# Gate columns spread on the chip, query tables and half of the key decay made by ScalarE, and a new deal of the gate dot products

## The edit

The gate's columns no longer come as one broadcast load of 2 MB. Three small loads put the eight rows of the gate on partitions 0, 64 and 96 of a cleared tile; VectorE splits them into three bf16 parts (five operations); GpSimd makes a selection tile; eight matmuls with the selection spread one column each over 128 partitions into two PSUM banks in turn, in the first two chunks, and ScalarE and VectorE copy four each to SBUF. Of the five query tables only the first is loaded; ScalarE makes the others, each from the one before it. The decay of keys of heads 4 to 7 goes from GpSimd to ScalarE (four operations of 128x64 a chunk). GpSimd's products go from 3, 2, 2, 2, 2, 3 to 3, 2, 3, 2, 3, 2 over a sequence. ScalarE's dots of chunk 22 come behind its row copy of chunk 23. VectorE's two casts of constants come in chunk 2, the loads are in another order, the mask is loaded in halves, and the filler matmuls at the start of chunks 0 and 1 are 10 in place of 20.

```diff
-            return 3 if n % NCH in (0, NCH - 1) else 2
+            return 3 if n % NCH in (0, 2, 4) else 2
...
             load_qk(0)
-            e.dma_start(mask[:], c_mask.rearrange("p (a b) -> p a b", a=2)).then_inc(ld_mask, 16)
+            w.wait_ge(raw_clear, 1)
+            for at_row in (0, 64, 96):
+                e.dma_start(gate_raw[at_row:at_row + E, :], gate_c.rearrange("(e d) -> e d", e=E)).then_inc(ld_gate, 16)
+            e.dma_start(small[:], c_small).then_inc(ld_const, 16)
+            for half in range(2):
+                e.dma_start(mask[:, half], c_mask.rearrange("p (a b) -> p a b", a=2)[:, half]).then_inc(ld_mask[half], 16)
             load_qk(1)
             load_kv(0)
-            e.dma_start(ktab[:], c_ktab.rearrange("p (a b) -> p a b", a=NCH)).then_inc(ld_const, 16)
-            e.dma_start(small[:], c_small).then_inc(ld_const, 16)
-            e.dma_start(gate_rows[:], gate).then_inc(ld_const, 16)
-            load_qtab(1)
+            e.dma_start(ktab[:], c_ktab.rearrange("p (a b) -> p a b", a=NCH)).then_inc(ld_ktab, 16)
+            e.dma_start(qtab[:, 1], c_qtab.rearrange("p (c a b) -> p c a b", c=NCH, a=NPAIR)[:, 1]).then_inc(ld_qtab, 16)
...
-                if n == 0:
-                    e.dma_start(gate_cols[:].rearrange("p e d -> p (e d)"), gate_c.partition_broadcast(P)).then_inc(ld_gate, 16)
...
+                if n == 1:
+                    w.wait_ge(gate_by_act, E // 2)
+                if n == 2:
+                    w.wait_ge(gate_by_dve, E // 2)
...
                 if c < NCH - 1:
                     w.wait_ge(decayed, decays_upto(n))
+                    w.wait_ge(keys_by_act, (H - KEY_ACT) * states_upto(n))
...
+            def spread_gate(x):
+
+                w.wait_ge(pick_made, 1)
+                w.wait_ge(part_made, 5)
+                if x >= 2:
+                    w.wait_ge((gate_by_act, gate_by_dve)[x % 2], x // 2)
+                e.matmul(psum[:, Y_BANKS[1 + x % 2], :], gate_pick[:, x, :], gate_parts[:], start=True, stop=True).then_inc(gate_spread, 1)
...
                     scores(n)
                     if n < 2:
-                        keep_busy(20, Y_BANKS[2])
+                        keep_busy(10, Y_BANKS[2])
+                    if n == 2:
+                        for x in range(E // 2, E):
+                            spread_gate(x)
                 if 1 <= n <= NT:
                     outputs(n - 1)
+                    if n == 1:
+                        for x in range(E // 2):
+                            spread_gate(x)
...
+            def next_table(c):
...
+                for a in range(NPAIR):
+                    e.activation(qtab[:, c, a, :], qtab[:, c - 1, a, :], ACT.Copy,
+                                 scale=per_chunk[:, a:a + 1]).then_inc(qtab_made, 1)
...
+            def decay_keys(n):
...
+                for h in range(KEY_ACT, H):
+                    e.activation(kdec[:, n % 2, h, :], k[:, h, :], ACT.Copy,
+                                 scale=ktab[:, c, h:h + 1]).then_inc(keys_by_act, 1)
...
+            decay_keys(0)
+            next_table(2)
             for n in range(NT + 3):
                 if 1 <= n <= NT:
                     keep_rows(n - 1)
+                if n == 1:
+                    for x in range(0, E, 2):
+                        w.wait_ge(gate_spread, x + 1)
+                        e.copy(gate_cols[:, x, :], psum[:, Y_BANKS[1], :]).then_inc(gate_by_act, 1)
+                if 1 <= n < NT and n % NCH < NCH - 1:
+                    decay_keys(n)
+                if 1 <= n <= NCH - 3:
+                    next_table(n + 2)
...
                     if m == NT - 1:
-                        w.wait_ge(ld_const, 48)
+
+                        keep_dots(m - 1)
                         e.mul(minus[:], ident, -1.0).then_inc(negated, 1)
...
-                elif 2 <= n < NT + 2:
...
+                elif 0 <= m < NT - 2:
+                    keep_dots(m)
...
-            w.wait_ge(ld_const, 48)
-            e.tensor_copy(before[:], small[:, at["before"][0]:at["before"][1]])
-            e.tensor_copy(lane[:], small[:, at["lane"][0]:at["lane"][1]]).then_inc(tabs_set, 1)
+
+            w.wait_ge(ld_gate, 48)
+            e.tensor_copy(gate_parts[:], gate_raw).then_inc(part_made, 1)
...
+            e.tensor_tensor(gate_rest, gate_raw, gate_parts[:], ALU.subtract).then_inc(part_made, 1)
...
+                if n == 1:
+                    for x in range(1, E, 2):
+                        w.wait_ge(gate_spread, x + 1)
+                        e.tensor_copy(gate_cols[:, x, :], psum[:, Y_BANKS[2], :]).then_inc(gate_by_dve, 1)
...
-                        e.tensor_tensor(kdec[:, n % 2], k.rearrange("p (h d) -> p h d", h=H),
-                                        ktab[:, c, :].unsqueeze(2).to_broadcast([P, H, Dh]), ALU.mult).then_inc(decayed, 1)
+                        e.tensor_tensor(kdec[:, n % 2, 0:KEY_ACT], k.rearrange("p (h d) -> p h d", h=H)[:, 0:KEY_ACT],
+                                        ktab[:, c, 0:KEY_ACT].unsqueeze(2).to_broadcast([P, KEY_ACT, Dh]),
+                                        ALU.mult).then_inc(decayed, 1)
```

More of the change, by code:

```diff
@@ L47, in tables @@
     n_tile = B * n_chunk
+    per_chunk = np.repeat(gamma ** P, Dh).reshape(n_pair, 2 * Dh).T
     small = {
+        "per_chunk": per_chunk,
+        "spread": (i[:, None] % 64 == np.arange(E)).astype(float) + (i[:, None] == 96 + np.arange(E)),
         "ident": np.eye(P),
@@ L170, in build @@
         GATE_ON_PE = (0, 1, NT - 1)
-        ld_mask = sem("ld_mask")
+        KEY_ACT = 4
+        ld_mask = [sem(f"ld_mask{i}") for i in range(2)]
+        ld_ktab = sem("ld_ktab")
         ld_const = sem("ld_const")
         ld_gate = sem("ld_gate")
-        ld_qtab = [sem(f"ld_qtab{c}") for c in range(NCH)]
+        ld_qtab = sem("ld_qtab")
         ld_qk = [sem(f"ld_qk{i}") for i in range(RING)]
@@ L185, in build @@
         ones_set = sem("ones_set")
+        raw_clear = sem("raw_clear")
+        pick_made = sem("pick_made")
+        part_made = sem("part_made")
+        gate_spread = sem("gate_spread")
+        gate_by_act = sem("gate_by_act")
+        gate_by_dve = sem("gate_by_dve")
         tabs_set = sem("tabs_set")
         state_clear = sem("state_clear")
+        qtab_made = sem("qtab_made")
         decayed = sem("decayed")
+        keys_by_act = sem("keys_by_act")
         scored = sem("scored")
@@ L249, in build @@
         ident = small[:, at["ident"][0]:at["ident"][1]]
+        spread = small[:, at["spread"][0]:at["spread"][1]]
+        per_chunk = small[:, at["per_chunk"][0]:at["per_chunk"][1]]
         prefer = small[:, at["prefer"][0]:at["prefer"][1]]
@@ L273, in build @@
         product = sbuf(attn, "product", [P, 2, D])
+        gate_raw, gate_rest = unused[:, 0], unused[:, 1]
+        gate_parts = sbuf(attn, "gate_parts", [P, D], BF16)
+        gate_pick = sbuf(attn, "gate_pick", [P, E, P], BF16)
         attn.close()
@@ L498, in load_kv @@
                 e.dma_start(chunk[:, n % RING, CH // 2:CH], qkv[n, :, CH // 2:CH]).then_inc(ld_kv[n % RING], 16)
-            def load_qtab(c):
-                e.dma_start(qtab[:, c], c_qtab.rearrange("p (c a b) -> p c a b", c=NCH, a=NPAIR)[:, c]).then_inc(ld_qtab[c], 16)
             load_qk(0)
-            e.dma_start(mask[:], c_mask.rearrange("p (a b) -> p a b", a=2)).then_inc(ld_mask, 16)
+            w.wait_ge(raw_clear, 1)
[4 more added lines that the diff above has]
+                e.dma_start(mask[:, half], c_mask.rearrange("p (a b) -> p a b", a=2)[:, half]).then_inc(ld_mask[half], 16)
             load_qk(1)
             load_kv(0)
-            e.dma_start(ktab[:], c_ktab.rearrange("p (a b) -> p a b", a=NCH)).then_inc(ld_const, 16)
-            e.dma_start(small[:], c_small).then_inc(ld_const, 16)
-            e.dma_start(gate_rows[:], gate).then_inc(ld_const, 16)
-            load_qtab(1)
+            e.dma_start(ktab[:], c_ktab.rearrange("p (a b) -> p a b", a=NCH)).then_inc(ld_ktab, 16)
+            e.dma_start(qtab[:, 1], c_qtab.rearrange("p (c a b) -> p c a b", c=NCH, a=NPAIR)[:, 1]).then_inc(ld_qtab, 16)
             load_kv(1)
             load_qk(2)
-            load_qtab(2)
+            e.dma_start(gate_rows[:], gate).then_inc(ld_const, 16)
             load_kv(2)
@@ L525, in sync_program @@
                     load_kv(n + RING - 1)
-                    if n + RING - 1 < NCH:
-                        load_qtab(n + RING - 1)
                 elif n < NT:
                     load_raw(n - (NT - RING + 1), w_mlp[FM - 1 - (n - (NT - RING + 1))])
-                if n == 0:
-                    e.dma_start(gate_cols[:].rearrange("p e d -> p (e d)"), gate_c.partition_broadcast(P)).then_inc(ld_gate, 16)
             for n in range(RING - 1, KEPT):
@@ L610, in gate_turn @@
                 w.wait_ge(row_out, n + 1)
-                w.wait_ge(ld_const, 48)
+                w.wait_ge(ld_const, 32)
                 for k in range(KD):
@@ L842, in keep_low, with keep_dots @@
```

(64 more changed lines are left out.)

## The program it belongs to

```python
B, H, S, Dh = 4, 8, 768, 64
for t in range(S):
    state = gamma[None, :, None, None] * state + np.einsum('bhd,bhe->bhde', k[:, :, t], v[:, :, t])
    y[:, :, t] = scale * np.einsum('bhd,bhde->bhe', q[:, :, t], state)
x = y.transpose(0, 2, 1, 3).reshape(3072, 512)

logits = x @ w_gate                     # (3072, 8)
# all (token, expert) pairs in falling order of logit; a token goes to the first
# expert that still has room (384 tokens each)
h = np.maximum(x[mask] @ w1[e], 0.0)    # per expert e, 512 -> 1024
out[mask] = h @ w2[e]                   # 1024 -> 512

h = x @ w_in                            # 512 -> 2048
g = np.maximum(h, 0.0) + np.log1p(np.exp(-np.abs(h)))
return g @ w_out
```

## Baseline

| what | value |
|---|---|
| time, median of 3 runs | 1033.5 us (1032.92 to 1038.46) |
| time of the profiled execution | 1034.78 us |
| its span in the profile | 1032.8 us |
| TensorE busy over the span | 97% |
| VectorE busy over the span | 71% |
| ScalarE busy over the span | 50% |
| GpSimd busy over the span | 15% |
| GpSimd busy from 60 to 120 us | 60 of 60 us |
| VectorE busy from 40 to 120 us | 80 of 80 us |
| ScalarE busy from 60 to 120 us | 36.0 of 60 us |

### One profiled run, no edit

How to read it: one execution, slowest core, us unless ns; L and a number is a source line. 1 busy time by engine, 2 the same in 40 slices (tenths; PEclk the granted TensorE clock), 3 DMA queues, 4 the chain that set the end, 5 groups by cost and what they waited for, 6 DMA issues and landing times.

```text
span 1032.8 us, 17048 instructions
## 1 busy us (share of the span) xinstructions
PE 1005.2 (97%) x6145; PEld 902.7 (87%) x6145; DVE 731.1 (71%) x2509; ACT 517.3 (50%) x1052; POOL 159.3 (15%) x146
## 2 busy tenths in 40 slices
PE   8999888899999999999999999999999999999997
PEld 7999844788889889988998889988998999989996
DVE  2899978887788778877887788778877643454321
ACT  1466555435463546354635463546354645453543
POOL 3799901100010002000200010001000110011001
PEclk9999989999999999999999999999999999999999
DMA  9888624510142014201430133013401350033000
GB/s 353 299 285 278 230 88 143 194 42 1 64 147 76 1 62 133 92 1 62 123 102 1 62 115 110 1 62 95 131 1 62 98 161 28 1 112 114 1 1 31
DMA packets 30276, 102.31 MB, mean 99 GB/s; under 512 B 3952, under 2 KB 4080, under 8 KB 30064
## 3 DMA queue, kind: packets, MB, share of 16 engines
q1 hardware_dynamic: 26352, 88.63, 26.0%
q0 software_dynamic: 3840, 12.59, 3.7%
HBM read 88.62 MB, written 12.58 MB: 98 GB/s over the span
## 4 chain that ended last, share of the span: by engine, by line
PE 83%; POOL 7%; DVE 5%; DMA 2%; issue 2%; ACT 1%; SPq 0%; POOLq 0%; DVEq 0%
PE psum L726 26%; PE psum L728 25%; PE psum L727 25%; POOL product L1294 4%; POOL kdec L1284 1%; POOL qdec L1280 1%; PE psum L588 1%; PE psum L719 1%; DMA rows_io<-x_rows,tok 1%; PE psum L657 1%; DMA gate_rows<-gate 1%; PE psum L646 1%; PE psum L574 1%; DVE hits L1014 1%; PE psum L604 1%
## 5 line engine op out<-in xcount | busy, mean ns | idle before, releaser
L1226 DVE SCALAR_TENSOR_TENSOR soft<-psum,soft 128x384 f32<-128x384 f32 x128 | 71.2, 556 | 129.1 <-ACT soft L907 128.6
L726 PE MATMUL psum<-mT_hi,kept 128*128 128x384 f32 x416 | 145.5, 350 | 0.0
L728 PE MATMUL psum<-mT_hi,kept 128*128 128x384 f32 x416 | 140.1, 337 | 0.0
L727 PE MATMUL psum<-mT_lo,kept 128*128 128x384 f32 x416 | 139.9, 336 | 0.0
L903 ACT ACTIVATE soft<-psum 128x384 f32<-128x384 f32 x128 | 63.0, 492 | 132.9 <-PE psum L728 132.9
L728 PE MATMUL psum<-kept,a_lo 128*128 128x512 f32 x312 | 123.6, 396 | 0.0
L727 PE MATMUL psum<-kept,a_hi 128*128 128x512 f32 x312 | 123.1, 394 | 0.0
L726 PE MATMUL psum<-kept,a_hi 128*128 128x512 f32 x312 | 122.0, 391 | 0.0
L1307 POOL DMA_INDIRECT rows_io<-x_rows,tok x24 | 25.2, 1051 | 577.0 <-DVE tok L1192 572.1
L913 ACT CAST a_hi<-soft 128x384 fp32r<-128x384 f32 x128 | 65.7, 513 | 92.8 <-DVE soft L1226 92.8
L726 PE MATMUL psum<-xT_hi,wa_hi 128*128 128x384 f32 x256 | 89.7, 350 | 0.4 <-DVE xT_lo L1199 0.4
(11 more groups left out here) (159 smaller groups left out, 2271.3 us busy)
## 6 DMA issues: line engine op xcount, KB each, us to landing
w_raw<-w_expert SPq DMA_DIRECT2D x64, 512.0 KB, 3.6
chunk<-qkv SPq DMA_DIRECT2D x48, 512.0 KB, 6.1
w_raw<-w_mlp SPq DMA_DIRECT2D x37, 512.0 KB, 3.5
x_rows<-row SPq DMA_DIRECT2D x24, 256.0 KB, 2.9
gate_cols<-gate_c SPq DMA_DIRECT2D x1, 2048.0 KB, 16.9
qtab<-c_qtab SPq DMA_DIRECT2D x5, 256.0 KB, 10.0
mask<-c_mask SPq DMA_DIRECT2D x1, 512.0 KB, 5.5
rows_io<-x_rows,tok POOLq DMA_INDIRECT x24, 3.5
```

What stands on the lines that cost most here:

```text
L726: e.matmul(o, lh, rh, start=start, stop=False, skip_group_check=True)
L727: e.matmul(o, lh, rl, start=False, stop=False, skip_group_check=True)
L728: return e.matmul(o, ll, rh, start=False, stop=stop, skip_group_check=True)
L1226: e.scalar_tensor_tensor(out=q, in0=psum[:, work_bank(("step", s)), 0:CAP], scalar=0.0, in1=q, op0=ALU.max, op1=ALU.add).then_inc(soft_don ...
```

## Timing with the edit

The kernel now needs 0.87% more time.

The changed kernel takes 1044.26 us (median of 4 runs, 1040.9 to 1045.35), the kernel before 1033.55 us (4 runs, 1032.92 to 1038.46). The ratio is 1.0087, with a 95% interval of 1.0054 to 1.0121: slower by about 0.9%, where 0.2% faster was forecast. The profiled execution of the changed kernel took 1045.35 us, its span 1043.6 us, 10.8 us above the span before.

A forecast was written before the change was run, and what follows sets the result against it. VectorE and GpSimd were taken to bound the attention stage, VectorE the slower after the change. Some 2 us gained steadily, 1.5 lost at the start and 1.5 gained at the end were summed to 2 to 3: 1031 us, range 1026 to 1036.

The forecast's parts named there:

- The first value matmuls were to start 2.5 us sooner: Start of attention stage: first value matmuls, at 12.87 us before, about 2.5 us sooner without VectorE's wait for three constant loads.
- The spread was to cost about 4 us between the first two chunks: Between the first two chunks: eight matmuls and eight copies, TensorE waiting for copies in two banks, about 4 us lost.
- The net start: Start of the attention stage: first value matmuls sooner against the spread of the gate columns, net 1.5 us lost.
- The steady stretch was to gain some 2 us by VectorE's dots: Three saturated sequences: one VectorE dot in 46 operations goes, about 0.6 us a sequence, VectorE then slower than GpSimd; some 2 us.
- The end was to gain 1.5 us: End of attention stage: ScalarE's row copy no longer behind GpSimd's last products, but three products instead of two remain; 1.5 us gained.
- ScalarE was to have room, with a loss of 0.5 us in each of 17 chunks as the way to a slower kernel: Some 57 decays fit 28.3 us idle; slower way: state copies and buffers delayed, ending near 1040 us; slower 0.11.

## Looking back

### Why the prediction was wrong

The forecast was 1031 us; it was 1044.26, on the other side and outside the range of 1026 to 1036. The forecast's three terms, 2 us gained in the steady stretch, 1.5 lost at the start and 1.5 gained at the end, add up to 2, not to 2 to 3. The main cause of the loss is the spread of the gate columns at the start. With the columns loaded by one broadcast again, and all the rest as changed, the kernel took 1032.79 us (0.9981 of the kernel before, 0.9955 to 1.0007); with the spread put alone into the kernel before it took 1042.25 us (1.0068, 1.0046 to 1.0091).

- *The first value matmuls were to start 2.5 us sooner.* This step failed worst. They started at 14.65 us in place of 12.87, and the first chunk's finished row came 2.5 us late. The forecast removed VectorE's wait for the constants and asked for no other. But TensorE's program has the scores of chunk 1 ahead of the values of chunk 0, and the new order of loads put the second chunk's queries behind the small gate loads, the constants and the masks: its scores began at 11.59 us, at 7.95 before. With the broadcast load again, and so without the gate loads ahead, they began at 8.89 and the first values at 11.95: even then 0.9 us sooner, not 2.5. And GpSimd's selection tile, ahead of the first decayed keys, waits for a semaphore that counts two loads, the small constants and the gate's rows, and the change moved the first forward and the second back: eight other loads stand between the two. The tile began at 16.29 us, the keys at 17.39. With TensorE at full clock, fillers in its gaps and the logits copied first, it had 3.4 us to wait for those keys. With the spread alone in the kernel before, and so the old order of loads, the tile came at 12.59 us and did not delay TensorE; there the first row was late by the constants and the clock.
- *The spread was to cost about 4 us between the first two chunks.* This was right: from the row of chunk 0 to that of chunk 1 it took 5.5 us before, 9.6 in the changed kernel, in the kernel before with the spread alone, and with fillers in the gaps at full clock: 4.1 us more. Each matmul waits for the copy of the one before it in its bank, and ScalarE first keeps the state and the row. The net start was forecast at 1.5 us lost; the second chunk's row came 6.6 us late, and the first step accounts for the difference.
- *The steady stretch was to gain some 2 us by VectorE's dots.* Right in direction, a little large: 1.4 us over the last 18 chunks, at an unchanged 0.61 us for each of VectorE's operations. The five other kernels with the new deal took 82.6 to 82.7 us there in place of 84.0. That VectorE and not GpSimd sets the pace there was not tested apart.
- *The end was to gain 1.5 us.* It lost 0.7. Chunk 22 has three products now, the third needs a buffer that ScalarE frees only after the transposed row, and its sum, two casts and the copy of the last logits follow one another on ScalarE. The forecast named the three products, but not the third one's wait for its buffer and what follows it on ScalarE.
- *ScalarE was to have room, with a loss of 0.5 us in each of 17 chunks as the way to a slower kernel.* The room was there: 58 decays left 14.5 of 28.3 us idle. The harm came in two chunks only, from the order and not from the load: the copy of the gate logits stood behind decays and tables, and TensorE waited 1.36 and 0.69 us for its bank. With those copies first, chunks 3 and 4 took 6.15 and 5.65 us in place of 9.2 each, and the kernel 1041.22 us; the fall of 3.0 us in the median would hold these 2 us of waits, though it is not clear of noise. The same two waits stand in the profile of the kernel with the broadcast load, whose median is 1032.79 us, so they alone do not make the change a loss.
- *The clock was no term of the sum.* In the profiled run 4.4 us of the loss were matmuls at 1.2 GHz in chunks 3 and 4, after gaps of 1.36 and 0.69 us. How much of the median loss this is stays rough. The mean granted clock was 0.982 to 0.991 in the 18 runs of the four kernels with the spread and no fillers in it, and 0.985 to 0.993 in the 10 with the broadcast. Of the kernel before, eleven runs at 0.991 or above took 1033.0 to 1033.8 us, nine at 0.986 took 1037.8 to 1039.5: 0.005 of clock is 5 us. The median clocks of the changed kernel (0.986) and of the kernel before (0.988) leave an estimated 2 us to the clock and the greater part to the waits. Single runs agree: at 0.990 the changed kernel took 1040.9 us, the kernel before 1033.25 and 1033.65. Which gap it follows could not be tied down: with the gaps of chunks 3 and 4 filled, it fell from 16 to 24 us, and the median stayed at 1044.39.

That the spread makes the loss is shown by the two kernels named first. How the loss divides is read from timelines only: 4.1 us for the copies between the first two chunks, and 3.4 us for the late selection tile where the new order of loads is in too. A kernel with the gate's rows on a semaphore of their own, which would price the tile, was not run.

### What to carry to other kernels

Before replacing a load, ask whether any engine waits for it. Here the kernel with a 2 MB broadcast load was no slower than the kernel before, and the work on TensorE in its place stood in the program's order and cost some 4 us in eight hand-overs through two PSUM banks. When loads are put in another order, go through every wait of the first operations, a semaphore that counts several loads above all: it is as late as the last of them. When an engine with idle time takes on work, what counts is what the new work is put in front of: a 0.16 us copy that frees a bank goes first.

### What the runs showed that was not expected

The same kernel has several times, and they go with the clock. The 30 runs of the kernel before fall into groups of 1033.0 to 1033.8, 1035.2 to 1035.9 and 1037.8 to 1039.5 us, with mean granted clocks of 0.989 to 0.992, 0.988 and 0.986. In profiles of the changed kernel and its variants the low stretch lies at 8 to 15 and 38 to 53 us, at 16 to 24, or at 16 to 28. The Trainium skill, "TensorE: Matmul & The Clock Gate", Part 1, has the two levels of 1.2 and 2.4 GHz and says that the same kernel gets to the higher one at different points from run to run; the mean clocks agree in so far as they differ between runs of one kernel, with 5 us between the groups here. Each kernel has only one profile, so no run shows the low stretch moving within one kernel.

The recorded clock can be wrong. TensorE from 16 to 20 us (stretch, its length, busy time and matmuls, granted clock, share and GB/s of the transfers), first in the changed kernel with the broadcast load again, then in the kernel before with the steady part of the change alone:

```profile
16.00:20.00 4.00, 4.00 (x26) 1.00 1.06 448
...
16.00:20.00 4.00, 4.00 (x26) 0.50 1.05 432
```

The first has a whole clock with 26 matmul records, as many as the second at half clock and in place of some 43; and its first sixteen value matmuls, at 11.95 us, took 3.62 us, against 1.97 at whole clock in the kernel with fillers in its gaps. The durations are the more likely: that run took 1040.57 us, another of the same kernel with the same mean clock, 0.991, took 1031.08. The Trainium skill, "TensorE: Matmul & The Clock Gate", section "Seeing it yourself", warns that the clock's events in a trace have been unreliable; this trace agrees. Estimates above that compare runs by their mean clock share this doubt.

Keeping TensorE busy held the clock in the one profile taken: with 152 more filler matmuls in the gaps of the first 26 us, the granted clock was 1.00 in every stretch to 134 us. Of that kernel's six runs four had a mean clock of 0.992 or 0.993, two 0.988 and 0.989. The median fell by 1 to 2 us, which is not clear of noise; the waits themselves remained.
